# Seven block products in two batches instead of four, and two mask pairs of GpSimd placed earlier, in an attention and mixture-of-experts kernel

## The chip, the cores and the metric

The program runs on 1 core of one Trainium2 chip. The metric is the device time of one execution in microseconds (us), lower is better. The engines are named as the profile names them: PE is TensorE (PEld its weight loads, which run beside the matmuls), DVE is VectorE, ACT is ScalarE, POOL is GpSimd, SP is SyncE, which issues the transfers.

## The reference

Three stages, one after the other: attention that keeps the 32 largest scores of a row, a mixture of 8 experts whose gates come from a Sinkhorn iteration, and a dense layer with a Mish-like activation. All data are float32.

```python
# attention: batch 2, 8 heads, 576 rows, head dimension 64
scores = scale * np.matmul(q, k.transpose(0, 1, 3, 2))
kth = np.partition(scores, -top_k, axis=-1)[..., -top_k:-top_k + 1]
scores = np.where(scores >= kth, scores, -1000000000.0)
attn = np.exp(scores - np.max(scores, axis=-1, keepdims=True))
attn = attn / (np.sum(attn, axis=-1, keepdims=True) + 1e-09)
x = np.matmul(attn, v)                      # becomes 1152 tokens x 512
# mixture: all 8 experts for every token, P from 8 Sinkhorn rounds
for e in range(E):
    h = np.maximum(x @ w1[e], 0.0)          # 512 -> 1024
    out += P[:, e:e + 1] * (h @ w2[e])      # 1024 -> 512
# dense layer, 512 -> 2048 -> 512
h = x @ w_in
sp = np.where(h > 20.0, h, np.log1p(np.exp(np.minimum(h, 20.0))))
y = (h * np.tanh(sp)) @ w_out
```

## The kernel before

Every engine's program is written out by hand, in its own order; engines meet by semaphores alone (`wait_ge` before an instruction, `then_inc` behind it). An engine takes its instructions strictly in the order written, so a wait holds up everything behind it on that engine. Matrix products with float32 precision are made of three products of a high and a low part (`_hi`, `_lo`): ACT copies out the high part, POOL or DVE subtracts it from the value for the low one.

**Attention (the first 200 us or so).** The 1152 rows are 9 tiles T of 128 rows, each with 8 heads h; "(1,1)" below is tile 1, head 1. For a head PE computes scores, ACT copies them to `s_sb` (4 buffers, by h % 4), DVE finds the 32 largest in four rounds of MAX8 and MATCH_REPLACE8 on two heads in turn (`pair_masked`), ACT computes the exponentials into `e_sb`, and the mask sets to zero what is below the 32nd value. In tiles 0 and 1 (but for (1,0)), and for odd heads of tile 2, the mask is made by POOL (`mask(T, h)`, L2279 and L2282: a compare and a multiplication), otherwise by DVE (L1761). PE then transposes the masked `e_sb` (`probs_transposed`, L799), and multiplies it by v (`attend`, L814 and L819). PE's order in a tile is for each head h: the transposes of head h - 4 (the heads 4 to 7 of the tile before for h < 4), the scores of h, then other work: key and query transposes, score rows of a parked tile (L789), and steps of the first experts (L959 and L966 for the first one, L934 up and L947 down afterwards). Once half of the heads of a tile are done, DVE computes the reciprocals of the row sums (`rinv`), and POOL normalises the four heads (`normalised(T, half)`, L2153, into `xn`); PE transposes `xn` (L829) for the experts. POOL's order of these calls is written out by hand at the end of its program.

**Block products (627 to 1001 us).** From expert 2 on, the second and the third block of tokens (384 each, HALF 0 and 1 here) share one Strassen-like scheme for the up projection: a pair p of 128-wide chunks of the hidden layer (4 pairs for an expert, 6 experts, 24 pairs numbered g) takes 7 block products instead of 8. A product is 6 matmuls of 384 columns (L1166); products go to two PSUM banks in turn (`HB_BANK` is "even", `HB_BANK + 1` is "odd"), and a bank is free again once its value was read. DVE adds the products up to the four hidden blocks (`hidden_pair`, L1934 to L1953, values in `m_r`), ACT takes the first product out of its bank (L1316, `m_r<-ps`), applies the relu and writes the high parts, DVE the low ones (L1922). The down projection of a pair is 36 matmuls of 512 columns (L1105, `down_pair`); it runs while the next pair's products are made, as a generator `downs` from which `products` takes a quarter behind products 2, 4, 6 and 7 (24 matmuls in quarters of 6 for the first pair):

```python
if n % 2 == 0 or n == PRODUCTS:
    while given[0] < count * ((n + 1) // 2) // ((PRODUCTS + 1) // 2):
        next(downs)
        given[0] += 1
```

Beside this ACT and POOL split the next pair's weights (`split_down`, `split_up`, `split_sums`; `down_lo`, `up_lo`, `sums_lo`), and at the first pair of an expert DVE adds the last expert's six output tiles to `acc` (L1908), three behind product 4 and three at the end.

**Dense layer (from 1001 us).** PE alternates up steps (L1233) and down steps (L1289); its first transposes of `acc` (`x2_transposed`, L1223) use the same two banks as the products did.

Of the kernel before, what the change touches and what calls it, by code (L numbers as in the profile page):

```python
# [11 lines left out]
def build(nc, q, k, v, w_gate, w1, w2, w_in, w_out, spill, out):  # L12
# [64 lines left out]
    with ctx:  # L77
# [3 lines left out]
        def sem(name):  # L81
            return ctx.enter_context(nc.semaphore(name))
# [65 lines left out]
        X2_BANKS = [HB_BANK + 1, HB_BANK, HB_BANK + 1] + [YB_BANK + t for t in range(PASSES[0] - BLK)]  # L148
# [41 lines left out]
        prod, s1_done, s2_done, s3_done = sem("prod"), sem("s1_done"), sem("s2_done"), sem("s3_done")  # L190
        c_done, hs_hi, hs_lo = sem("c_done"), sem("hs_hi"), sem("hs_lo")
# [238 lines left out]
        PRODUCTS = 7  # L430
# [3 lines left out]
        def number(e, p):  # L434

            return NP * (e - FROM) + p
# [260 lines left out]
        def _(pe):  # L702
# [421 lines left out]
            def down_pair(e, p):  # L1124
# [5 lines left out]
                for chunk, half in ((0, 0), (1, 0), (0, 1), (1, 1)) if in_order else ((0, 0), (1, 1), (0, 1), (1, 0)):  # L1130
                    pe.wait_ge(hs_lo, 4 * number(e, p) + {(0, 0): 1, (1, 1): 2, (0, 1): 3, (1, 0): 4}[chunk, half])
# [15 lines left out]
            def products(e, p, downs, count):  # L1147
# [15 lines left out]
                def product(n, bank, xs, ws):  # L1163
# [5 lines left out]
                    if n % 2 == 0 or n == PRODUCTS:  # L1169
                        while given[0] < count * ((n + 1) // 2) // ((PRODUCTS + 1) // 2):  # L1170
                            next(downs)
                            given[0] += 1
# [82 lines left out]
            pe.wait_ge(c_done, 4 * PAIRS - 1)  # L1255
# [52 lines left out]
        def _(act):  # L1308
# [306 lines left out]
            def hidden_pair(e, p, following=True):  # L1615
# [5 lines left out]
                copy(m_r[:, 0, 0:BT], ps[:, HB_BANK, 0:BT]).then_inc(s1_done, 1)  # L1621
                split_down(e, p)
# [6 lines left out]
                nc.scalar.activation(hidden_of(h_hi, p, 1, 1), m_r[:, 3, 0:BT], ACT.Relu).then_inc(hs_hi, 1)  # L1629
                act.wait_ge(c_done, 4 * g + 3)  # L1630
                nc.scalar.activation(hidden_of(h_hi, p, 0, 1), m_r[:, 2, 0:BT], ACT.Relu).then_inc(hs_hi, 1)
# [103 lines left out]
        def _(dve):  # L1735
# [176 lines left out]
            def hidden_pair(e, p):  # L1912
# [3 lines left out]
                h11, u2, u3, h22 = (m_r[:, i, 0:BT] for i in range(4))  # L1916
# [12 lines left out]

                dve.wait_ge(prod, PRODUCTS * g + 2)  # L1930
                dve.wait_ge(s1_done, g + 1)
# [14 lines left out]
                v_.tensor_tensor(h22, even, u3, ALU.add).then_inc(c_done, 1)  # L1946
                v_.tensor_tensor(u2, even, u2, ALU.add).then_inc(s2_done, 1)
                dve.wait_ge(prod, PRODUCTS * g + 6)
                v_.tensor_tensor(u3, odd, u3, ALU.add).then_inc(c_done, 1)
                low(2, 1, 1, h22)  # L1950
                dve.wait_ge(prod, PRODUCTS * g + 7)
                dve.wait_ge(s2_done, 2 * g + 2)
                v_.tensor_tensor(u2, even, u2, ALU.add).then_inc(c_done, 1)  # L1953
# [3 lines left out]
                low(3, 0, 1, u3)  # L1957
# [180 lines left out]
        def _(pool):  # L2138
# [166 lines left out]
            normalised(0, 0, reused=False)  # L2305
            normalised(0, 1, reused=False)
            mask(1, 1)
# [6 lines left out]
            normalised(1, 0)  # L2314
            normalised(1, 1)
            mask(2, 1)
# [77 lines left out]
```

## Time and profile before

| | |
|---|---|
| median of 3 runs | 1223.32 us (1222.39 to 1223.55) |
| profiled execution | 1223.74 us, of which its span (first to last instruction) 1221.2 us |
| PE busy | 1187.4 us, 97% of the span |
| DVE busy | 871.3 us, 71% |
| ACT busy | 684.6 us, 56% |
| POOL busy | 649.7 us, 53% |
| granted TensorE clock, mean | 0.990 of 2.4 GHz |

How to read it: the profile is one execution, so its stretches add up to its own 1223.74 us, which is 0.42 us above the median. PE is busy nearly all the time, and its matmuls are pipelined, each one starting before the one ahead has ended; so "busy" hides small losses between matmuls, and the starts of successive matmuls say more than their durations. Where PE does wait, the profile names the instruction that released it.

### The profile page before, as it was taken

The numbers are of one execution on the slowest core, as the hardware profiler recorded it, in microseconds if no ns is written. First come the engines' busy times: TensorE is split into PE (matmuls) and PEld (weight loads), VectorE is DVE, ScalarE is ACT, GpSimd is POOL, SyncE is SP. The second block draws the span as 40 slices with busy tenths as digits, with TensorE's granted clock in tenths as the row PEclk, the third lists the DMA queues.
The fourth block names the chain that finished last, engine by engine and source line by source line (L and its number), as shares of the span: only waits on it lengthen the run. The fifth ranks groups of instructions, "written<-read, shape, count | busy, mean of one in ns | idle before, by whom it ended". The sixth has DMA issues, their size and how long they took to land.

```text
span 1221.2 us, 19517 instructions
## 1 busy us (share of the span) xinstructions
PE 1187.4 (97%) x6644; PEld 1063.7 (87%) x6644; DVE 871.3 (71%) x1551; ACT 684.6 (56%) x1228; POOL 649.7 (53%) x402
## 2 busy tenths in 40 slices
PE   6789999999999999999999999999999999999998
PEld 5677889999999998899888998899888988998877
DVE  7989997989888961456756555655565647887876
ACT  7767766667777764442343333333333337888776
POOL 4866966566565668753487666666666630000000
PEclk8989999999999999999999999999999999999999
DMA  8124334232342323332232232212222122222230
GB/s 181 27 78 129 124 107 146 84 122 92 116 127 88 113 89 103 121 112 70 88 119 95 69 95 69 87 60 94 69 89 74 43 65 85 70 70 87 87 129 35
DMA packets 148391, 113.15 MB, mean 93 GB/s; under 512 B 30689, under 2 KB 122849, under 8 KB 148321
## 3 DMA queue, kind: packets, MB, share of 16 engines
q1 hardware_dynamic: 148320, 112.24, 29.3%
q8 instruction: 41, 0.67, 0.2%
q14 instruction: 30, 0.24, 0.1%
HBM read 105.14 MB, written 7.08 MB: 92 GB/s over the span
## 4 chain that ended last, share of the span: by engine, by line
PE 90%; DVE 5%; POOL 2%; issue 2%; ACT 0%; DMA 0%; POOLq 0%; DVEq 0%
PE ps L1105 17%; PE ps L934 16%; PE ps L947 15%; PE ps L1166 14%; PE ps L1289 8%; PE ps L1233 8%; PE ps L819 4%; DVE top L1765 2%; DVE work L1767 2%; PE ps L799 2%; PE ps L763 2%; POOL s_sb L2279 1%; PE ps L814 1%; POOL e_sb L2282 1%; POOL w_lo L2198 0%
## 5 line engine op out<-in xcount | busy, mean ns | idle before, releaser
L2198 POOL TENSOR_TENSOR w_lo<-w_raw,w_hi 128x1024 fp32r<-128x1024 f32 x90 | 219.9, 2443 | 131.8 <-ACT w_hi L1316 68.4
L1316 ACT ACTIVATE w_hi<-w_raw 128x1024 fp32r<-128x1024 f32 (+1 forms) x172 | 179.8, 1046 | 0.4 <-DMA w_raw<-in_k 0.4
L1765 DVE MAX8 top<-work 128x8 f32<-128x576 f32 x216 | 152.4, 747 | 0.0
L934 PE MATMUL ps<-x_hi,w_hi 128*128 128x384 f32 (+3 forms) x384 | 128.7, 335 | 1.1 <-POOL x_lo L2193 1.0
L934 PE MATMUL ps<-x_hi,w_lo 128*128 128x384 f32 (+3 forms) x384 | 127.4, 332 | 0.0
L934 PE MATMUL ps<-x_lo,w_hi 128*128 128x384 f32 (+3 forms) x384 | 127.3, 331 | 0.0
L1105 PE MATMUL ps<-w_hi,h_lo 128*128 128x512 f32 x296 | 117.1, 396 | 0.0
L1105 PE MATMUL ps<-w_lo,h_hi 128*128 128x512 f32 x296 | 116.9, 395 | 0.0
L1105 PE MATMUL ps<-w_hi,h_hi 128*128 128x512 f32 x296 | 115.3, 390 | 0.0
L1767 DVE MATCH_REPLACE8 work<-top,work 128x576 f32<-128x576 f32 x144 | 105.9, 743 | 0.0
L1922 DVE SCALAR_TENSOR_TENSOR h_lo<-m_r,h_hi 128x384 fp32r<-128x384 f32 x96 | 94.2, 999 | 14.5 <-ACT h_hi L1624 14.2
L2205 POOL TENSOR_TENSOR ha_lo<-h_f,ha_hi 128x384 fp32r<-128x384 f32 (+1 forms) x72 | 71.8, 997 | 53.0 <-ACT ha_hi L1445 52.8
L2241 POOL TENSOR_TENSOR w_lo<-w_raw,w_hi 128x1024 fp32r<-128x1024 f32 x24 | 57.7, 2404 | 63.8 <-ACT w_hi L1316 63.8
L2230 POOL TENSOR_TENSOR w_lo<-w_raw,w_hi 128x1024 fp32r<-128x1024 f32 x24 | 57.7, 2405 | 54.3 <-ACT w_hi L1316 54.3
L947 PE MATMUL ps<-w_hi,ha_hi 128*128 128x512 f32 x208 | 83.7, 403 | 1.2 <-POOL ha_lo L2205 1.2
L947 PE MATMUL ps<-w_hi,ha_lo 128*128 128x512 f32 x208 | 82.1, 395 | 0.0
L947 PE MATMUL ps<-w_lo,ha_hi 128*128 128x512 f32 x208 | 81.8, 393 | 0.0
L934 PEld LDWEIGHTS ps<-x_hi,w_hi 128*128 128x128 f32 x384 | 72.2, 188 | 4.8 <-POOL x_lo L2193 2.3
L934 PEld LDWEIGHTS ps<-x_lo,w_hi 128*128 128x128 f32 x384 | 72.2, 188 | 2.1
L934 PEld LDWEIGHTS ps<-x_hi,w_lo 128*128 128x128 f32 x384 | 72.2, 188 | 1.3
L1444 ACT ACTIVATE h_f<-ps 128x384 f32<-128x384 f32 (+1 forms) x72 | 34.4, 477 | 64.9 <-PE ps L934 64.7
L819 PE MATMUL ps<-vones,pT 128*128 128x65 f32 (+1 forms) x640 | 69.9, 264 | 0.0
(212 smaller groups left out, 3270.7 us busy)
## 6 DMA issues: line engine op xcount, KB each, us to landing
w_raw<-in_moe_w SPq DMA_DIRECT2D x288, 256.0 KB, 2.9
w_raw<-in_moe_w_in SPq DMA_DIRECT2D x32, 256.0 KB, 2.7
w_raw<-in_moe_w_out SPq DMA_DIRECT2D x32, 256.0 KB, 2.9
spill<-y_out SPq DMA_DIRECT2D x5, 768.0 KB, 4.3
y_in<-spill SPq DMA_DIRECT2D x5, 768.0 KB, 4.4
vones<-in_v SPq DMA_DIRECT2D x8, 256.0 KB, 5.9
q_parts<-in_q SPq DMA_DIRECT2D x8, 256.0 KB, 4.0
out<-acc SPq DMA_DIRECT2D x8, 256.0 KB, 2.6
```

The source lines that it names most:

```text
L819: last = nc.tensor.matmul(ps[r:r + n, O_BANK, O_COL + a * DV:O_COL + (a + 1) * DV], pT[:, a, c, r:r + n], vones[:, b, c, h - 1 + a, :], st ...
L934: last = nc.tensor.matmul(ps[:, bank, 0:w], wt[:, s, 0, c * P:(c + 1) * P], xt[:, c, token:token + w], start=(n == 0), stop=(n == len(term ...
L947: last = nc.tensor.matmul(ps[:, bank + t, 0:DM], ht(t * P), wt[:, s, 1, :], start=(first and n == 0), stop=(final and n == 2))
L1105: yield nc.tensor.matmul(ps[:, YB_BANK + t, 0:DM], ht, wt[:, s, 1, :], start=(start and n == 0), stop=(stop and n == 2))
L1166: last = nc.tensor.matmul(ps[:, bank, 0:BT], wt[:, c * P:(c + 1) * P], xt[:, c, :], start=(i == 0), stop=(i == len(terms) - 1))
L1233: last = nc.tensor.matmul(ps[:, h2_bank(u), 0:w], wt[:, F % RING, 0, c * P:(c + 1) * P], xt[:, c, token:token + w], start=(n == 0), stop=( ...
L1289: last = nc.tensor.matmul(ps[:, bank, 0:DM], hidden2(ht, F, t * P, P), wt[:, F % RING, 1, :], start=(f == 0 and n == 0), stop=(f == NF2 - ...
L1316: return nc.scalar.activation(dst, src, ACT.Copy)
L1765: last = v_.max(top[:, b, op // 2, :], src)
L1767: last = v_.match_replace(work[:, par, :], top[:, b, op // 2, :], src, LOWEST)
L1922: v_.scalar_tensor_tensor(out=hidden_of(h_lo, p, chunk, half), in0=h, scalar=0.0, in1=hidden_of(h_hi, p, chunk, half), op0=ALU.max, op1=AL ...
L2198: g_.tensor_tensor(w_lo[:, s, :, :].rearrange("p a n -> p (a n)"), w_raw[:, s, :, :].rearrange("p a n -> p (a n)"), w_hi[:, s, :, :].rearr ...
```

## The change

Two edits, independent of each other. The first is in the block products: the downs are taken in two halves, behind products 4 and 7, instead of in quarters behind 2, 4, 6 and 7, so products 1 to 4 and 5 to 7 follow each other. ACT copies the second product out of its bank into `m_d` (a new semaphore `s0_done` tells of it), as it did with the first one, and DVE's first sum reads that copy. The order of the products and of the hidden blocks changes with it (5 is now the old 6, 6 the old 5; the hidden block (0,1) comes second), and the banks of the last ones swap, so that the first transposes behind (`X2_BANKS`) swap too. The second edit is in POOL's order: in tiles 1 and 2 the mask of head 1 now stands between the two calls of `normalised`, no longer behind both.

```diff
-                    if n % 2 == 0 or n == PRODUCTS:
-                        while given[0] < count * ((n + 1) // 2) // ((PRODUCTS + 1) // 2):
+                    if n in (FIRST, PRODUCTS):
+                        while given[0] < (count // 2 if n == FIRST else count):
                             next(downs)
                             given[0] += 1
...
-                    pe.wait_ge(c_done, 4 * g)
+                    pe.wait_ge(s2_done, 2 * g)
                 product(1, HB_BANK, x(0, X_1), w(0, 0))
                 pe.wait_ge(t_lo_done, g + 1)
+                if not begin:
+                    pe.wait_ge(c_done, 4 * g)
...
                 product(2, HB_BANK + 1, x2, t(T2))
                 pe.wait_ge(s1_done, g + 1)
                 product(3, HB_BANK, x(2, X_1), w(0, 2))
-                pe.wait_ge(s2_done, 2 * g + 1)
+                pe.wait_ge(s0_done, g + 1)
...
                 product(4, HB_BANK + 1, x3, t(T3))
+                pe.wait_ge(s3_done, g + 1)
+                product(5, HB_BANK + 1, x(2, X_2), t(T4))
                 pe.wait_ge(c_done, 4 * g + 1)
-                product(5, HB_BANK, x1, t(T1))
-                pe.wait_ge(s3_done, g + 1)
-                product(6, HB_BANK + 1, x(2, X_2), t(T4))
-                pe.wait_ge(s2_done, 2 * g + 2)
-                product(7, HB_BANK, x4, w(1, 2))
+                product(6, HB_BANK, x1, t(T1))
+                pe.wait_ge(c_done, 4 * g + 2)
+                product(7, HB_BANK + 1, x4, w(1, 2))
...
                 copy(m_r[:, 0, 0:BT], ps[:, HB_BANK, 0:BT]).then_inc(s1_done, 1)
+                act.wait_ge(prod, PRODUCTS * g + 2)
+                act.wait_ge(s2_done, 2 * g)
+                copy(m_d[:, 0, 0:BT], ps[:, HB_BANK + 1, 0:BT]).then_inc(s0_done, 1)
                 split_down(e, p)
...
-                v_.tensor_tensor(u2, odd, h11, ALU.add).then_inc(s2_done, 1)
+                v_.tensor_tensor(u2, m_d[:, 0, 0:BT], h11, ALU.add).then_inc(s2_done, 1)
                 dve.wait_ge(prod, PRODUCTS * g + 3)
                 v_.tensor_tensor(h11, even, h11, ALU.add).then_inc(c_done, 1)
-                low(1, 0, 0, h11)
                 dve.wait_ge(prod, PRODUCTS * g + 4)
                 dve.wait_ge(s2_done, 2 * g + 1)
-                v_.tensor_tensor(u3, odd, u2, ALU.add).then_inc(s3_done, 1)
+                v_.tensor_tensor(h22, odd, u2, ALU.add).then_inc(s3_done, 1)
+                low(1, 0, 0, h11)
...
-                v_.tensor_tensor(h22, even, u3, ALU.add).then_inc(c_done, 1)
+                v_.tensor_tensor(h12, odd, h22, ALU.add).then_inc(c_done, 1)
...
             normalised(0, 0, reused=False)
+            mask(1, 1)
             normalised(0, 1, reused=False)
-            mask(1, 1)
...
             normalised(1, 0)
+            mask(2, 1)
             normalised(1, 1)
-            mask(2, 1)
```

How the edits move instructions. PE at the first pair inside the loop over experts, before: the end of product 2 (weights `t_hi`, `t_lo`), then the first downs (L1105).

```order
L1166 MATMUL ps<-x_hi,t_hi 128x384
L1166 MATMUL ps<-x_lo,t_hi 128x384
L1166 MATMUL ps<-x_hi,t_lo 128x384
L1127 ISA
L1131 ISA [waits w_lo_done]
L1136 ISA [waits hs_lo]
L1105 MATMUL ps<-w_hi,h_hi 128x512 [waits yb_added]
L1105 MATMUL ps<-w_lo,h_hi 128x512
```

The same place of PE in the change, where the lines are one further down (L1167 is a product's matmul).

```order
L1167 MATMUL ps<-x_hi,t_hi 128x384
L1167 MATMUL ps<-x_lo,t_hi 128x384
L1167 MATMUL ps<-x_hi,t_lo 128x384
L1167 MATMUL ps<-x_hi,w_hi 128x384 [waits s1_done]
L1167 MATMUL ps<-x_lo,w_hi 128x384
L1167 MATMUL ps<-x_hi,w_lo 128x384
```

Behind product 2 there now stands product 3, which waits for ACT's copy of product 1 and had a quarter of the downs ahead of it before.

POOL behind the first two halves of normalised rows, before: `xn` twice, then the mask of (1,1) (L2279 and L2282), then the low parts of queries.

```order
L2153 TENSOR_TENSOR xn<-o_sb,rinv 128x256 [waits r_inv] x2
L2279 TENSOR_SCALAR s_sb<-s_sb,top 128x576 [waits e_ready,topk]
L2282 TENSOR_TENSOR e_sb<-e_sb,s_sb 128x576 [waits chosen]
L2158 TENSOR_TENSOR q_parts<-q_parts 128x8x64 [waits q_high]
```

The same place of POOL in the change, where the lines are five further down.

```order
L2158 TENSOR_TENSOR xn<-o_sb,rinv 128x256 [waits r_inv]
L2284 TENSOR_SCALAR s_sb<-s_sb,top 128x576 [waits e_ready,topk]
L2287 TENSOR_TENSOR e_sb<-e_sb,s_sb 128x576 [waits chosen]
L2158 TENSOR_TENSOR xn<-o_sb,rinv 128x256 [waits r_inv]
L2163 TENSOR_TENSOR q_parts<-q_parts 128x8x64 [waits q_high]
```

The compare and the multiplication of the mask have moved ahead of the second `xn`, and with it ahead of that one's wait for `r_inv`; in tile 2 the same happens to the mask of (2,1).

## Rows read from the trace of the kernel before

**Rows 1.** Stretches: length, busy us (instructions) of PE, PEld, DVE, ACT, POOL, clock, DMA.

```profile
64.30:68.56 4.26, 0.00 (x1) 0.00 (x1) 4.22 (x11) 1.75 (x3) 3.77 (x4) 0.93 0.41 138
68.56:77.91 9.35, 8.76 (x52) 8.29 (x52) 9.35 (x21) 4.95 (x12) 8.01 (x6) 0.67 0.01 2
85.55:105.09 19.54, 19.54 (x148) 17.43 (x148) 19.14 (x42) 12.89 (x30) 9.38 (x6) 1.00 0.40 126
124.88:164.45 39.57, 38.87 (x281) 35.92 (x281) 37.62 (x75) 29.68 (x63) 32.98 (x22) 1.00 0.31 99
660.00:990.00 330.00, 330.00 (x1641) 296.98 (x1640) 187.65 (x276) 114.30 (x168) 213.15 (x124) 1.00 0.24 78
```

**Rows 2.** What PE waited for, whole run: us in total, times, longest.

```profile
PE ps L799 <- POOL e_sb L2282: 9.7, 6, 4.3
```

**Rows 3.** PE in order of time, 68 to 125 us: start, us, instruction, [idle before].

```profile
68.56 1.11 PE L799 MATMUL ps<-ident,e_sb 128*128 128x128 f32 x4 [4.26 <-POOL e_sb L2282]
79.04 0.60 PE L799 MATMUL ps<-ident,e_sb 128*128 128x128 f32 x4
112.74 0.66 PE L799 MATMUL ps<-ident,e_sb 128*128 128x128 f32 x4 [1.44 <-POOL e_sb L2282]
124.88 0.50 PE L947 MATMUL ps<-w_hi,ha_hi 128*128 128x512 f32 x1 [1.19 <-POOL ha_lo L2205]
```

**Rows 4.** POOL in order of time, 60 to 113 us.

```profile
60.91 1.12 POOL L2153 TENSOR_TENSOR xn<-o_sb,rinv 128x256 f32<-128x256 f32 x1 [2.92 <-DVE rinv L1776]
64.70 0.61 POOL L2153 TENSOR_TENSOR xn<-o_sb,rinv 128x256 f32<-128x256 f32 x1 [2.67 <-DVE rinv L1776]
65.30 1.72 POOL L2279 TENSOR_SCALAR s_sb<-s_sb,top 128x576 f32<-128x576 f32 x1
67.10 1.40 POOL L2282 TENSOR_TENSOR e_sb<-e_sb,s_sb 128x576 f32<-128x576 f32 x1
...
72.72 1.41 POOL L2282 TENSOR_TENSOR e_sb<-e_sb,s_sb 128x576 f32<-128x576 f32 x1
...
105.09 1.11 POOL L2153 TENSOR_TENSOR xn<-o_sb,rinv 128x256 f32<-128x256 f32 x1 [4.60 <-DVE rinv L1776]
```

**Rows 5.** ACT in order of time, 59 to 86 us.

```profile
59.09 0.78 ACT L1403 ACTIVATE e_sb<-s_sb,negmax 128x576 f32<-128x576 f32 x1
...
84.79 0.66 ACT L1316 ACTIVATE s_sb<-ps 128x576 f32<-128x576 f32 x1
```

**Rows 6.** DVE in order of time, 59 to 86 us.

```profile
59.13 1.42 DVE L1765 MAX8 top<-work 128x8 f32<-128x576 f32 x2
...
85.55 0.76 DVE L1765 MAX8 top<-s_sb 128x8 f32<-128x576 f32 x1 [3.77 <-ACT s_sb L1316]
```

**Rows 7.** Stretches of PE alone: one pair, its product 7, product 2, a quarter of downs.

```profile
687.12:702.83 15.71, 15.71 (x80) 1.00 0.21 67
699.68:700.74 1.07, 1.07 (x7) 1.00 0.58 173
688.18:689.22 1.04, 1.04 (x7) 1.00 0.00 0
689.22:691.30 2.08, 2.08 (x10) 1.00 0.00 0
```

**Rows 8.** The chain that ended last: start, us, line and count (all of 512 columns).

```profile
568.52 3.42 PE ps L947 x15
...
1145.44 2.72 PE ps L1233 x12
...
1172.93 2.94 PE ps L1233 x12
```

**Rows 9.** ACT's copy of product 1 and DVE's sum behind product 5, in the next pair.

```profile
704.09 0.49 ACT L1316 ACTIVATE m_r<-ps 128x384 f32<-128x384 f32 x1 [1.94 <-PE ps L1166]
712.46 0.56 DVE L1946 TENSOR_TENSOR m_r<-ps,m_r 128x384 f32<-128x384 f32 x1 [2.01 <-PE ps L1166]
```

More of the change, by code:

```diff
@@ L147, in build @@
         HB_BANK, YB_BANK = 0, 2
-        X2_BANKS = [HB_BANK + 1, HB_BANK, HB_BANK + 1] + [YB_BANK + t for t in range(PASSES[0] - BLK)]
+        X2_BANKS = [HB_BANK, HB_BANK + 1, HB_BANK] + [YB_BANK + t for t in range(PASSES[0] - BLK)]
         Y2_BANKS = ((2, 3, 5, 6, 7), (4, 5, 2, 3))
@@ L190, in build @@
         prod, s1_done, s2_done, s3_done = sem("prod"), sem("s1_done"), sem("s2_done"), sem("s3_done")
+        s0_done = sem("s0_done")
         c_done, hs_hi, hs_lo = sem("c_done"), sem("hs_hi"), sem("hs_lo")
@@ L429, in build @@
         PAIRS = (E - FROM) * NP
-        PRODUCTS = 7
+        PRODUCTS, FIRST = 7, 4
         X_1, X_2 = slice(BT, 2 * BT), slice(2 * BT, 3 * BT)
@@ L1130, in down_pair @@
                 for chunk, half in ((0, 0), (1, 0), (0, 1), (1, 1)) if in_order else ((0, 0), (1, 1), (0, 1), (1, 0)):
-                    pe.wait_ge(hs_lo, 4 * number(e, p) + {(0, 0): 1, (1, 1): 2, (0, 1): 3, (1, 0): 4}[chunk, half])
+                    pe.wait_ge(hs_lo, 4 * number(e, p) + {(0, 0): 1, (0, 1): 2, (1, 1): 3, (1, 0): 4}[chunk, half])
                     hi, lo = hidden_of(h_hi, p, chunk, half), hidden_of(h_lo, p, chunk, half)
@@ L1254, in _ @@
             (u0, token0, _, width0), (u1, token1, _, width1) = units_of(0)
-            pe.wait_ge(c_done, 4 * PAIRS - 1)
+            pe.wait_ge(s2_done, 2 * PAIRS)
             x2_transposed(0)
@@ L1628, in hidden_pair @@
                 act.wait_ge(c_done, 4 * g + 2)
-                nc.scalar.activation(hidden_of(h_hi, p, 1, 1), m_r[:, 3, 0:BT], ACT.Relu).then_inc(hs_hi, 1)
+                nc.scalar.activation(hidden_of(h_hi, p, 0, 1), m_r[:, 3, 0:BT], ACT.Relu).then_inc(hs_hi, 1)
                 act.wait_ge(c_done, 4 * g + 3)
-                nc.scalar.activation(hidden_of(h_hi, p, 0, 1), m_r[:, 2, 0:BT], ACT.Relu).then_inc(hs_hi, 1)
+                nc.scalar.activation(hidden_of(h_hi, p, 1, 1), m_r[:, 2, 0:BT], ACT.Relu).then_inc(hs_hi, 1)
                 act.wait_ge(c_done, 4 * g + 4)
@@ L1915, in hidden_pair @@
                 g = number(e, p)
-                h11, u2, u3, h22 = (m_r[:, i, 0:BT] for i in range(4))
+                h11, u2, h22, h12 = (m_r[:, i, 0:BT] for i in range(4))
                 even, odd = ps[:, HB_BANK, 0:BT], ps[:, HB_BANK + 1, 0:BT]
@@ L1928, in add @@
                         add_tile(e - 1, i)
-                dve.wait_ge(prod, PRODUCTS * g + 2)
-                dve.wait_ge(s1_done, g + 1)
+                dve.wait_ge(s0_done, g + 1)
                 if not (begin and p == 0):
                     dve.wait_ge(hs_lo, 4 * g)
-                v_.tensor_tensor(u2, odd, h11, ALU.add).then_inc(s2_done, 1)
+                v_.tensor_tensor(u2, m_d[:, 0, 0:BT], h11, ALU.add).then_inc(s2_done, 1)
                 dve.wait_ge(prod, PRODUCTS * g + 3)
                 v_.tensor_tensor(h11, even, h11, ALU.add).then_inc(c_done, 1)
-                low(1, 0, 0, h11)
                 dve.wait_ge(prod, PRODUCTS * g + 4)
                 dve.wait_ge(s2_done, 2 * g + 1)
-                v_.tensor_tensor(u3, odd, u2, ALU.add).then_inc(s3_done, 1)
+                v_.tensor_tensor(h22, odd, u2, ALU.add).then_inc(s3_done, 1)
+                low(1, 0, 0, h11)
                 if not begin:
@@ L1945, in hidden_pair @@
                 dve.wait_ge(s3_done, g + 1)
-                v_.tensor_tensor(h22, even, u3, ALU.add).then_inc(c_done, 1)
+                v_.tensor_tensor(h12, odd, h22, ALU.add).then_inc(c_done, 1)
+                dve.wait_ge(prod, PRODUCTS * g + 6)
+                v_.tensor_tensor(h22, even, h22, ALU.add).then_inc(c_done, 1)
                 v_.tensor_tensor(u2, even, u2, ALU.add).then_inc(s2_done, 1)
-                dve.wait_ge(prod, PRODUCTS * g + 6)
-                v_.tensor_tensor(u3, odd, u3, ALU.add).then_inc(c_done, 1)
-                low(2, 1, 1, h22)
+                low(2, 0, 1, h12)
                 dve.wait_ge(prod, PRODUCTS * g + 7)
                 dve.wait_ge(s2_done, 2 * g + 2)
-                v_.tensor_tensor(u2, even, u2, ALU.add).then_inc(c_done, 1)
+                v_.tensor_tensor(u2, odd, u2, ALU.add).then_inc(c_done, 1)
                 if begin:
@@ L1956, in hidden_pair @@
                     add(1)
-                low(3, 0, 1, u3)
+                low(3, 1, 1, h22)
                 low(4, 1, 0, u2)
```

## The prediction

> **What bounds the kernel now.** I read the stretches first, for the stage that each edit touches. In the pair loop PE is busy for all of 330 us out of 330, while DVE, ACT and POOL work 188, 114 and 213 us of it [rows 1]: there only a change in PE's own stream counts, as long as no new wait comes up. In the attention stage it is the other way round: at 64.30 PE stands still for 4.26 us, and in the 9.35 us behind that its granted clock is 0.67 on average, that is, mostly at 1.2 of its two levels of 1.2 and 2.4 GHz [rows 1]. The list of PE's waits, which I read second, has one large entry, for POOL's masked `e_sb`: 9.7 us in 6 waits [rows 2]. Then PE in order of time: the 4.26 us end at 68.56, another such wait of 1.44 us ends at 112.74, and one of 1.19 us for POOL's `ha_lo` at 124.88 [rows 3]. From 124.88 to 164.45 PE misses only 0.70 us [rows 1], so it is the bound from there on, and what it gains before 124.88 reaches the end. Last I read POOL, ACT and DVE around 60 us for what the mask of (1,1) really waits for. POOL ends the first half of normalised rows at 62.03, then idles 2.67 us until DVE has the second half's `rinv`, and makes the mask only from 65.30 to 68.50 [rows 4]. The mask's own inputs had long been there: the exponentials at 59.87 [rows 5], the 32nd value at 60.55, when the MAX8 pair that began at 59.13 ended [rows 6]. So PE, at 68.56, waits for an instruction that was queued behind a wait of something else.
>
> **The POOL edit, step by step.** Compare and multiplication take 3.2 us (65.30 to 68.50) [rows 4]. Put at 62.03 they end at 65.24, and PE starts the transposes of (1,1) at 65.3 instead of 68.56: 3.26 us earlier. The second half of `xn` then ends at 65.85 instead of 65.31; PE needs it only for transposes that come after scores and query transposes, so its 0.5 us are hidden. Behind it POOL's low parts of queries come about 1.4 us earlier.
>
> The second step is the clock. PE's wait shrinks from 4.26 to 1.0 us. Behind the waits of 1.44 and 1.19 us at 112.74 and 124.88 the clock stays at 1.00 [rows 1, 3], so I take it to stay up here too. The 9.35 us up to 77.91 at 0.67 are then worth 9.35 x 0.67 = 6.3 us, and PE is at that place at about 71.6; 1.1 us more bring it to where it stood at 79.04, in front of the transposes of (1,2). Here it meets the next mask, which ends at 74.13 [rows 4] and does not move, since it waits for DVE. So PE stands at 74.2 instead of 79.04, 4.85 us ahead, with 1.5 us of slack in it.
>
> The third step is DVE. At 85.55 it has waited 3.77 us for the scores of (1,7), which ACT copied from 84.79 to 85.45, behind PE [rows 5, 6]. With PE 4.85 us ahead they are there at 80.6, before DVE asks for them at 81.78, so the 3.77 us vanish and DVE's later results, `rinv` among them, come 3.77 us earlier.
>
> The fourth step is tile 2. PE is busy without a gap from 85.55 to 105.09 [rows 1] and up to 111.30, where the 1.44 us wait for the mask of (2,1) begins [rows 3]; less 4.85 that is 106.45. POOL's first half of tile 1's rows starts at 105.09 - 3.77 = 101.3 and takes 1.1 us [rows 4]; the mask behind it ends at 105.65. So this wait goes too, and PE is 4.85 + 1.44 = 6.3 us ahead. The wait at 124.88 stays: `ha_lo` hangs on POOL's `x_lo`, that on ACT's copy of x, and that on PE's own transposes of `xn`, so the whole chain moves by the same 6.3 us. DVE's masks for the heads of tile 2, 3.77 us earlier, are still ahead of PE, as (2,2) shows by the same arithmetic. Value: **-6.3 us**. Bounds: 0, if a later wait gives all back; and from above all 9.7 us of [rows 2].
>
> **The block product edit.** First what it takes away. A product right behind downs takes 1.07 us, one behind another product 1.04; nine downs behind products take 2.08 us, 0.231 each [rows 7], while 12 matmuls of 512 columns in a steady stretch take 2.72, 0.227 each [rows 8]. So each change from one kind to the other costs PE something: 0.03 us on the products' side and, counting 18 downs as 2.08 + 9 x 0.227 = 4.12 against 2 x 2.08, 0.04 us on the downs' side. Two of four such rounds go in a pair: 2 x 0.07 = 0.14 us, of its 15.71 [rows 7]. The stretch of 15 downs at 3.42 us [rows 8] would give more, 0.07 on the downs' side and 0.20 in a pair; products alone give 0.06. I take 0.14, since it uses the slower rate of the two. 23 pairs: **-3.2 us**, between -1.4 and -4.6; the first pair, with 24 downs, gains next to nothing.
>
> The Trainium skill has a rule that speaks against any gain here: "TensorE: Matmul & The Clock Gate", in Part 1 under "Wait - 56ns, not 53.3ns?", says that warm back-to-back matmuls start N / 2.4 GHz plus about 2.5 ns apart, whatever stood before. By it a pair would be 42 x 162.5 + 36 x 215.8 ns = 14.6 us (an estimate from that page) in either order, and the edit worth nothing. The row has 15.71 us, so on this chip the streams do not run at that rule, and I go by the rows.
>
> What it adds: one copy of ACT, 0.49 us a pair [rows 9], on an engine that is busy a third of the stage; nothing on DVE or POOL. The extra copy puts `split_down` about 1.1 us later on ACT, but the sum that lets it go on to `split_up` comes about 2 us earlier, since product 3 no longer stands behind a quarter of downs; POOL, which idles a third of the stage, ends its part for the next pair sooner, not later. DMA: the loads follow POOL's low parts, so they shift with these and nothing is added.
>
> What gets tighter: three waits of PE now look at results of the product before last. ACT's copy starts 0.19 us behind its product (702.83 + 1.07 to 704.09) and takes 0.49 [rows 9], so it is done 0.68 us behind; the next product but one is due 1.04 us behind, its first weight load some 0.17 us (one matmul) sooner, at 0.87. The same holds for products 3 and 4. Product 7 waits for DVE's sum behind product 5, which by the analogous row starts 0.18 us behind (that product ends 2 x (1.07 + 1.04) + 2 x 2.08 + 1.07 us after 702.83, at 712.28) and takes 0.56 [rows 9]: 0.74 against 0.87. Room of 0.1 to 0.2 us, so I cost these waits at nothing; if a wait does come late, the up steps at 1172.93, which wait for DVE, show its price: 2.94 instead of 2.72 us, 0.22 each [rows 8]. Queued behind such a wait is all of PE.
>
> Sum: -6.3 - 3.2 = -9.5 us. The profiled execution took 1223.74 us, so 1214.2; the median of the runs is 0.4 lower: **1213.8**.
>
> **The rivals.** *The clock falls all the same.* Around 66 to 75 us PE still has three short pauses. If the clock goes to 1.2 GHz there as it did, the stretch takes its 9.35 us again and not 6.3, so PE's lead shrinks by 3.1 to 1.7 us; tile 2's 1.44 us come on top: -3.1 instead of -6.3, so 1217.0. Against it: shorter waits left the clock alone in rows 3.
>
> *Order is worth nothing on PE.* If the small losses belong to something else (a product behind four others may not stay at 1.04), the first edit gives 0 and the POOL edit alone 1217.0. For it the skill's rule, against it [rows 7].
>
> *Product 7 waits in each pair.* DVE's sum has the least room. 24 x 0.22 = 5.3 us back: 1219.1.
>
> *Slower: the copies come too late.* ACT's second copy is issued behind two waits, product 2 and the last use of `m_d`. If PE sees the three results later than their turn in each pair, 24 x 3 x 0.22 = 15.8 us come back, and the sum is +6.3: 1229.6. It decides from a lateness of 9.5 / 72 = 0.13 us per wait, that is, if these results take some 0.3 us longer than [rows 9] say. Nothing in the trace shows that.
>
> *The POOL edit gives its lead back.* If DVE, whose lead is smaller, becomes the bound of tile 2, 3.77 of the 6.3 us remain: 1216.3.
>
> **How the numbers follow.** Chances: the forecast 0.55; the clock 0.15; order worth nothing 0.09; product 7 late 0.08; lead given back 0.08; copies late 0.05. 0.2% is 2.4 us, about what a measurement of this kernel can tell from no change. All cases but the last are faster by more than that, with some allowance for two of them at once (the clock and product 7 together give 1222.3): faster 0.91, same 0.04, slower 0.05. The range goes from 1212.3 (the upper bound of the product edit, 1.4 us more) to 1219.2, which takes in all single rivals but the slower one.
>
> **What the profile of the changed kernel would show.** PE's wait for `e_sb` near 65 us about 1.0 us long and none in tile 2; the clock at 1.00 from 65 to 80; DVE without the 3.77 us wait; PE at the first L947 at about 118.6 instead of 124.88, and at the first block product 6.3 us earlier than at 627.1. A pair would take 15.57 us, with no idle time of PE between products. I am wrong if PE shows gaps ahead of products 3, 4 or 7, if the clock falls behind 65 us, or if a wait for masks by DVE appears in tile 2 or 3.

## The result, and the profile of the changed kernel

The changed kernel took 1215.91 us (median of 6 runs, 1215.25 to 1216.04) against 1223.28 us for the kernel before (6 runs, 1222.28 to 1223.55): a ratio of 0.9941, 95% interval 0.993 to 0.9951. It is 7.4 us faster where 9.5 us were forecast. The profiled execution took 1215.87 us. Its page gives the span, and the busy time of each engine:

```profile
span 1214.1 us, 19552 instructions
PE 1182.4 (97%) x6644; PEld 1061.5 (87%) x6644; DVE 893.9 (74%) x1551; ACT 696.0 (57%) x1252; POOL 658.1 (54%) x402
```

The stretches of the changed kernel, to be laid beside [rows 1] (length, then busy us and instructions of PE, PEld, DVE, ACT, POOL, then granted clock and DMA):

```profile
64.00:66.00 2.00, 1.21 (x11) 0.97 (x10) 1.97 (x5) 1.91 (x6) 1.68 (x3) 1.00 1.03 337
68.00:74.00 6.00, 5.19 (x46) 4.68 (x44) 6.00 (x12) 3.01 (x9) 2.40 (x2) 1.00 0.00 0
74.00:76.00 2.00, 1.21 (x10) 1.21 (x11) 2.00 (x5) 0.98 (x2) 2.00 (x2) 1.00 0.04 8
80.00:120.00 40.00, 36.95 (x273) 32.24 (x271) 39.93 (x82) 29.22 (x66) 28.75 (x19) 1.00 0.46 141
651.49:667.07 15.58, 15.58 (x80) 14.09 (x78) 9.47 (x13) 5.93 (x9) 10.61 (x6) 1.00 0.47 151
```

The clock stays at 1.00 where it was at 0.67 on average. The last row is one steady pair: 15.57 us from first product to first product, PE busy throughout, as forecast. The new thing is DVE in the fourth row: 39.93 busy of 40 us.

What PE waited for, whole run (us in total, times, longest), beside [rows 2]:

```profile
PE ps L800 <- POOL e_sb L2287: 6.4, 5, 2.8
PE ps L948 <- POOL ha_lo L2210: 2.2, 2, 1.7
PE ps L742 <- ACT p_rest L1319: 1.3, 2, 0.9
```

And PE in order of time (start, us, instruction, wait ahead of it), beside [rows 3]:

```profile
65.04 0.66 PE L800 MATMUL ps<-ident,e_sb 128*128 128x128 f32 x4 [0.79 <-POOL e_sb L2287]
...
74.79 0.66 PE L800 MATMUL ps<-ident,e_sb 128*128 128x128 f32 x4 [1.01 <-POOL e_sb L2287]
...
106.93 0.60 PE L800 MATMUL ps<-ident,e_sb 128*128 128x128 f32 x4
...
109.11 0.66 PE L742 MATMUL ps<-ident,q_parts 128*128 128x128 f32 x4 [0.95 <-ACT p_rest L1319]
...
120.16 0.50 PE L948 MATMUL ps<-w_hi,ha_hi 128*128 128x512 f32 x1 [1.72 <-POOL ha_lo L2210]
```

Read the starts against those of before: PE is 3.5 us ahead at 65.04 (68.56), 4.25 at 74.79 (79.04), 5.8 at 106.93 (112.74), and 4.7 at 120.16 (124.88). At the first block product, 623.03 us against 627.14, 4.1 us are left. From there to the first transposes behind the pairs it is 371.1 us against 374.1, 3.0 less. So inside the spans the product edit gave about what was forecast (3.2) and the POOL edit 4.1 instead of 6.3 us; the span is 7.1 us shorter, and the other 0.8 us between the two profiled times lie outside the spans. Most of these come with the product edit: time less span is 1.75 to 1.85 us in every run of a kernel that has it, and 2.2 to 2.6 us in the runs of the kernel before and of that with the masks alone. The forecast had nothing for this, and no trace shows what it is.

Where did 2.2 us go? POOL first, from 60 us on, as in [rows 4] (the last two rows are for later):

```profile
60.67 1.12 POOL L2158 TENSOR_TENSOR xn<-o_sb,rinv 128x256 f32<-128x256 f32 x1 [2.91 <-DVE rinv L1782]
61.78 1.72 POOL L2284 TENSOR_SCALAR s_sb<-s_sb,top 128x576 f32<-128x576 f32 x1
63.58 1.40 POOL L2287 TENSOR_TENSOR e_sb<-e_sb,s_sb 128x576 f32<-128x576 f32 x1
65.30 0.61 POOL L2158 TENSOR_TENSOR xn<-o_sb,rinv 128x256 f32<-128x256 f32 x1 [0.32 <-DVE rinv L1782]
...
123.13 2.37 POOL L2203 TENSOR_TENSOR w_lo<-w_raw,w_hi 128x1024 fp32r<-128x1024 f32 x1
125.46 1.24 POOL L2210 TENSOR_TENSOR ha_lo<-h_f,ha_hi 128x256 fp32r<-128x256 f32 x1
```

The mask (lines 2284 and 2287) stands where the 2.67 us of idle time were, and yet the second half of the rows waits for `rinv` once more. DVE, with the second half's sums of tile 0 and of tile 1, and a mask of its own in tile 2:

```profile
64.02 0.99 DVE L1780 TENSOR_SCALAR rsum<-o_sb 128x4 f32<-128x4 f32 x1
65.04 0.18 DVE L1782 RECIPROCAL rinv<-rsum 128x4 f32<-128x4 f32 x1
...
104.69 1.01 DVE L1780 TENSOR_SCALAR rsum<-o_sb 128x4 f32<-128x4 f32 x1
...
123.55 2.57 DVE L1767 SCALAR_TENSOR_TENSOR e_sb<-s_sb,top,e_sb 128x576 f32<-128x576 f32 x1
```

In the kernel before DVE's same two additions, of 4 numbers a partition:

```profile
64.25 0.16 DVE L1774 TENSOR_SCALAR rsum<-o_sb 128x4 f32<-128x4 f32 x1
...
108.43 0.16 DVE L1774 TENSOR_SCALAR rsum<-o_sb 128x4 f32<-128x4 f32 x1
```

In the changed kernel they are six times as long, and the first ends at 65.01, 0.03 us behind POOL's multiplication (64.98). Before, POOL stood idle there, since it was waiting for just this result. DVE loses 0.83 and 0.85 us, in a stage in which it has no idle time left to lose. The Trainium skill has this in "SBUF — State Buffer", "Who interferes with whom": `tensor_scalar` can run in a mode that takes the port pair which VectorE shares with GpSimd, and whoever issues second blocks until the other's instruction has ended. The end at 65.01 agrees with it.

This collision isn't all. The lead had grown to 5.8 us at 106.93, and 0.6 us of it came back at 109.11, where PE waits for ACT's `p_rest`. The same place of PE in the kernel before, and in a run of the next section in which no addition is held up (the one with two reciprocals):

```profile
114.36 0.66 PE L741 MATMUL ps<-ident,q_parts 128*128 128x128 f32 x4 [0.34 <-ACT p_rest L1316]
...
108.50 0.66 PE L742 MATMUL ps<-ident,q_parts 128*128 128x128 f32 x4 [0.95 <-ACT p_rest L1319]
```

This wait is 0.94 to 0.96 us in every profile with mask (2,1) moved, with the additions or without them, and 0.33 or 0.34 in all the others. ACT there, first in the changed kernel, then in the kernel before:

```profile
107.35 1.06 ACT L1319 ACTIVATE w_hi<-w_raw 128x1024 fp32r<-128x1024 f32 x1
108.77 0.28 ACT L1319 ACTIVATE p_rest<-ps 128x128 f32<-128x128 f32 x1
...
113.54 0.60 ACT L1316 ACTIVATE pT<-ps 128x512 f32<-128x512 f32 x1 [0.94 <-PE ps L803]
114.03 0.27 ACT L1316 ACTIVATE p_rest<-ps 128x128 f32<-128x128 f32 x1
```

Before, ACT stood waiting for PE's transposes; now PE comes earlier, and ACT's copies of what it transposed are queued behind a weight split (`w_hi`). Two more waits follow, for `ha_lo`: 1.72 instead of 1.19 us at 120.16, and one at 153.01 that the kernel before doesn't have. Ahead of the first of them DVE's mask and a split of POOL collide:

```profile
112.69 1.28 DVE L1767 SCALAR_TENSOR_TENSOR e_sb<-s_sb,top,e_sb 128x576 f32<-128x576 f32 x1
...
113.31 2.92 POOL L2203 TENSOR_TENSOR w_lo<-w_raw,w_hi 128x1024 fp32r<-128x1024 f32 x1
...
153.01 0.50 PE L948 MATMUL ps<-w_hi,ha_hi 128*128 128x512 f32 x1 [0.52 <-POOL ha_lo L2210]
```

The split takes 2.36 to 2.42 us where it has no such neighbour. The long split and both longer waits are in all six profiles with mask (2,1) moved and the additions kept, and in none of the others; what leads to the wait at 153.01 I did not follow. So the 2.2 us are about 0.6 at the mask of (1,2), 0.6 behind ACT's split and 0.5 at each `ha_lo`.

### The profile page after: what moved, and what is told of

Same layout as the page of the kernel before. It is cut to its first block, busy times and chain, and to the rows that moved or that the text cites. A ratio compares the mean times of both kernels' runs of the same rounds, so it can differ in the third digit from the quotient of the medians.

```text
span 1214.1 us, 19552 instructions
## 1 busy us (share of the span) xinstructions
PE 1182.4 (97%) x6644; PEld 1061.5 (87%) x6644; DVE 893.9 (74%) x1551; ACT 696.0 (57%) x1252; POOL 658.1 (54%) x402
## 4 chain that ended last, share of the span: by engine, by line
PE 87%; DVE 11%; issue 2%; ACT 0%; POOL 0%; DMA 0%; DVEq 0%
PE ps L1106 17%; PE ps L935 15%; PE ps L948 15%; PE ps L1167 14%; PE ps L1292 8%; PE ps L1236 8%; DVE top L1771 5%; DVE work L1773 5%; PE ps L820 3%; PE ps L800 2%; PE ps L764 2%; PE ps L815 1%; PE ps L1048 0%; PE ps L1226 0%; PE ps L751 0%
## 5 line engine op out<-in xcount | busy, mean ns | idle before, releaser
L2203 POOL TENSOR_TENSOR w_lo<-w_raw,w_hi 128x1024 fp32r<-128x1024 f32 x90 | 219.2, 2435 | 130.5 <-ACT w_hi L1319 67.0
L1928 DVE SCALAR_TENSOR_TENSOR h_lo<-m_r,h_hi 128x384 fp32r<-128x384 f32 x96 | 115.7, 1207 | 1.2
L2246 POOL TENSOR_TENSOR w_lo<-w_raw,w_hi 128x1024 fp32r<-128x1024 f32 x24 | 58.0, 2417 | 108.0 <-ACT w_hi L1319 108.0
L820 PEld LDWEIGHTS ps<-vones,pT 128*128 128x128 f32 (+1 forms) x640 | 69.5, 185 | 0.0
```

The lines of the kernel that those rows point to most:

```text
L820: last = nc.tensor.matmul(ps[r:r + n, O_BANK, O_COL + a * DV:O_COL + (a + 1) * DV], pT[:, a, c, r:r + n], vones[:, b, c, h - 1 + a, :], st ...
L1928: v_.scalar_tensor_tensor(out=hidden_of(h_lo, p, chunk, half), in0=h, scalar=0.0, in1=hidden_of(h_hi, p, chunk, half), op0=ALU.max, op1=AL ...
L2203: g_.tensor_tensor(w_lo[:, s, :, :].rearrange("p a n -> p (a n)"), w_raw[:, s, :, :].rearrange("p a n -> p (a n)"), w_hi[:, s, :, :].rearr ...
```

## The experiments

One execution can be up to a microsecond ahead of another before either edit acts: DVE's first `rinv` of tile 0 lies between 59.50 and 60.90 us in the runs below (60.65 in the kernel before). So for the POOL edit I give "PE's lead" as the start of the first block product against 627.14 us, less what DVE was ahead at that `rinv`; the changed kernel has 4.11 - 0.24 = 3.9 us. (Where the additions are left out the first `rinv` comes 0.2 us earlier by that alone, and the lead is up to 0.2 us more than I give.) The lead is counted from one execution, and a slow one: its span was 1221.2 us, while the runs of the kernel before beside the groups have median spans of 1220.1 to 1220.2. So leads can be compared with each other, but as gains over the kernel before they may be 1 us too large. The kernel before had medians of 1222.56, 1222.56 and 1222.6 us beside the three groups of four runs (first four, next four, last four).

**Each edit alone.** First the changed kernel with the masks where they were:

```diff
-            mask(1, 1)
             normalised(0, 1, reused=False)
+            mask(1, 1)
...
-            mask(2, 1)
             normalised(1, 1)
+            mask(2, 1)
```

> The changed kernel with the two masks put back to where the kernel before has them on POOL. Theory (the two edits lie in different stages and add up): the loop over pairs is 3.0 us shorter as in the changed kernel, all before 627 us is as before, 1220.2 us. Rival (part of the 7.4 us comes from an interplay, for instance from the second copy on ScalarE in the stage ahead): more than 0.6 us away from 1220.2 us.

Measured: 1218.84 us (ratio 0.997, 0.9957 to 0.9982), 3.7 us faster where 3.0 were due. By its number, 1.4 us under 1220.2, the rival's condition is met, but no interplay is needed for it. The kernel before was itself 0.7 us faster in this group than the 1223.28 that the theory went by. And of the 3.7 us 0.6 lie outside the spans: the median span is 1217.05 us against 1220.1, 3.05 less where 3.0 were due. The pair is 15.57 us, as in the changed kernel. In the profile the first block product already lies at 626.11, though nothing before it is changed: the stretch at half clock behind 66 us was shorter in this execution (granted clock 0.81 from 66 to 75 us; 0.62 in the kernel before and in the run with mask (2,1) alone). So a microsecond of this stage is a matter of the execution.

The other way round, the kernel before with only the masks moved:

```diff
+            mask(1, 1)
             normalised(0, 1, reused=False)
-            mask(1, 1)
...
+            mask(2, 1)
             normalised(1, 1)
-            mask(2, 1)
```

> The kernel before with only the two masks moved on POOL. Theory: PE reaches the first block product 4.1 us earlier and nothing is given back behind it, 1219.2 us. Rival (the block loop takes part of the lead back when its products are in the old order): 1220 us or above. VectorE's two row sums that lie beside a POOL mask (near 64 and 105 us) take about 1.0 us here too, if the mask's place is what lengthens them.

Measured: 1219.78 us (1218.95 to 1221.27; ratio 0.9978, 0.9968 to 0.9988), 2.8 us faster. The addition took 0.99 and 1.01 us here as well. PE's lead in the profiled execution, which took 1221.27 us, is only 2.4 us, and its stretches show a second reason (columns as in those of the changed kernel):

```profile
68.00:74.00 6.00, 5.33 (x47) 4.82 (x45) 6.00 (x13) 2.96 (x9) 2.25 (x2) 1.00 0.00 0
74.00:76.00 2.00, 1.06 (x5) 1.06 (x6) 2.00 (x5) 0.61 (x1) 2.00 (x2) 0.67 0.00 0
76.00:78.00 2.00, 2.00 (x11) 2.00 (x10) 2.00 (x6) 1.45 (x4) 1.92 (x2) 0.50 0.03 8
```

Behind the wait of 1.02 us that ends at 74.94 the clock falls to 1.2 GHz for some 3 us. In the changed kernel the same wait of 1.01 us left it alone. So neither expectation is met as it stands: the loop gives nothing back (374.1 us, as before), the clock does, in this execution, the slowest of the nine. Alone the two edits gave 3.7 and 2.8 us, together 7.4 and, in a second group, 5.8: they add up as far as this can be measured, and by these medians the POOL edit is worth some 2 to 4 us.

**The addition on DVE taken away.** In the changed kernel, and then in the kernel before, the reciprocal reads the sums in place:

```diff
-                v_.tensor_scalar(rsum[:, hs], o_sb[:, hs, D], EPS, None, ALU.add).then_inc(r_sum, 1)
-                dve.wait_ge(r_sum, 2 * T + half + 1)
-                v_.reciprocal(rinv[:, hs], rsum[:, hs]).then_inc(r_inv, 1)
+                v_.reciprocal(rinv[:, hs], o_sb[:, hs, D]).then_inc(r_inv, 1)
```

> The changed kernel in which the reciprocal reads the row sums where they lie, so that the small addition of 1e-9 ahead of it on VectorE is left out. Theory (the two additions that a POOL mask stretches from 0.16 to 1.0 us are what VectorE loses, and it bounds this stage): VectorE is 0.8 us earlier behind 64 us and 1.7 us earlier behind 105 us, the first block product comes 1.2 to 1.9 us earlier, 1214.2 us. Rival 1 (VectorE's loss costs nothing, since PE's own waits for ScalarE's p_rest and POOL's ha_lo hold the rest back): 1215.5 to 1216 us. Rival 2 (any small VectorE instruction is held up there, so the reciprocal now takes the 0.8 us): 1215.5 to 1216 us as well, and the reciprocal shows 0.9 us instead of 0.1 to 0.2 near 64 us.

> The same edit made to the kernel before, where POOL stands idle during the two additions and each takes 0.16 us. Theory (the gain in the changed kernel is the collision, not the work left out): within 0.5 us of the kernel before, 1222.9 us. Rival (the additions cost as much without a mask beside them): 1.2 us or more faster, 1222 us or below.

Measured in the changed kernel: 1213.17 us (1212.17 to 1213.4; ratio 0.9921, 0.9908 to 0.9935), PE's lead 6.5 us, 2.6 more than in the changed kernel, where 1.2 to 1.9 were due. The reciprocal at 63.82, inside POOL's multiplication (63.38 to 64.79), took 0.17 us: it isn't held up, as the same section of the Trainium skill has it for one input from SBUF outside that mode. So both rivals fall. But the control missed: the kernel before gained 1.8 us (1220.8 us; ratio 0.9987, 0.9978 to 0.9996), not 0.5 at most, and its rival's condition is met. At its first block product it is 2.6 us ahead; 1.15 of these were there at its first reciprocal (0.2 of them by the addition left out), the other 1.5 count. The additions, two in each tile, cost something without a mask beside them too. Of the 2.6 us that PE's lead gained in the changed kernel that leaves about 1.1 for the collision, a difference of differences that can't carry much, so these two runs don't tell the collision from the work left out.

**The addition replaced by a reciprocal.** This keeps the work and changes only its kind:

```diff
-                v_.tensor_scalar(rsum[:, hs], o_sb[:, hs, D], EPS, None, ALU.add).then_inc(r_sum, 1)
+                v_.reciprocal(rsum[:, hs], o_sb[:, hs, D]).then_inc(r_sum, 1)
                 dve.wait_ge(r_sum, 2 * T + half + 1)
-                v_.reciprocal(rinv[:, hs], rsum[:, hs]).then_inc(r_inv, 1)
+                v_.reciprocal(rinv[:, hs], o_sb[:, hs, D]).then_inc(r_inv, 1)
```

> The changed kernel in which a reciprocal of the same size stands in the place of the small addition (1e-9 is not added, the first reciprocal's output is not used). VectorE has as many instructions and as long ones as in the changed kernel. Theory (a POOL mask holds up the addition, not a reciprocal): both reciprocals take 0.17 to 0.18 us near 64 and 104 us and the time is 1.3 to 2.2 us under the changed kernel. Rival (what helped in the run without the addition was only its work and its place in the queue): within 0.4 us of the changed kernel.

Beside it ran the changed kernel:

> The changed kernel itself once more, to stand beside the next three: 7.4 us under the kernel before, so about 1215.5 us where before gives 1222.9 us.

DVE in the run with two reciprocals:

```profile
64.20 0.17 DVE L1780 RECIPROCAL rsum<-o_sb 128x4 f32<-128x4 f32 x1
64.41 0.18 DVE L1782 RECIPROCAL rinv<-o_sb 128x4 f32<-128x4 f32 x1
...
104.07 0.17 DVE L1780 RECIPROCAL rsum<-o_sb 128x4 f32<-128x4 f32 x1
```

POOL's multiplication beside the first of them:

```profile
63.77 1.41 POOL L2287 TENSOR_TENSOR e_sb<-e_sb,s_sb 128x576 f32<-128x576 f32 x1
```

Measured: 1214.52 us (1213.63 to 1215.05) against 1216.8 us (1214.9 to 1217.59) for the changed kernel, 2.3 us less; in the profiles PE's lead is 5.3 against 3.8 us, 1.5 more. The changed kernel missed its own expectation: it was 5.8 us under the kernel before here, not 7.4, with three of its six runs at 1217.56 to 1217.59. Held against the 7.4 us of its first runs, the 8.0 us of the two reciprocals are only 0.6 more. The rival (within 0.4 us) falls by the leads and by the medians of this group: with as many instructions of the same length it is the kind of instruction under POOL's mask that costs. The two ratios to the kernel before, 0.9929 (0.9916 to 0.9941) and 0.9948 (0.9935 to 0.9962), overlap a little, so the size is known only to lie between 0.6 and 2.3 us.

This run also shows what is left of the forecast's path without the collision. PE was 4.9 us ahead at the mask of (1,2) (74.17, forecast 4.85) and 6.4 at the one of (2,1):

```profile
106.32 0.60 PE L800 MATMUL ps<-ident,e_sb 128*128 128x128 f32 x4
...
113.20 0.39 PE L935 MATMUL ps<-x_hi,w_hi 128*128 128x256 f32 x1 [0.74 <-POOL x_lo L2198]
```

From there 0.6 us came back at `p_rest` (above) and 0.4 at `x_lo`, for which PE waits 0.74 us and waited 0.34 before; POOL took 1.67 instead of 1.27 us for it, and began it beside DVE's mask (111.22 to 112.02).

**One mask at a time**, in the changed kernel. First (1,1) alone, then (2,1) alone:

```diff
-            mask(2, 1)
             normalised(1, 1)
+            mask(2, 1)
```

> The changed kernel with mask (2,1) put back behind the second half of the rows, so that only mask (1,1) is moved. Theory: the addition near 104 us takes 0.16 us again, (1,1) brings PE 3.5 to 4.2 us at (1,2), and of that 3 us are left at the first block product: 1216.5 us. Rival (the moved mask (2,1) is worth nothing or costs, since its collision takes back what it brings): the same time as the changed kernel or less.

```diff
-            mask(1, 1)
             normalised(0, 1, reused=False)
+            mask(1, 1)
```

> The changed kernel with mask (1,1) put back, so that only mask (2,1) is moved. Theory: PE waits 4 to 6 us for e_sb near 65 us and the clock is at half for a stretch behind it, as in the kernel before; the addition near 108 us takes 1.0 us; the first block product comes 0.5 to 1.5 us earlier than without the POOL edit: 1219.0 us. Rival (the second mask carries most of the gain, as PE's queue behind tile 2 goes on from it): 1217 us or below.

Measured: 1216.54 us (0.9946, 0.9933 to 0.9958) with mask (1,1) alone and 1219.23 us (0.9968, 0.9956 to 0.998) with (2,1) alone. PE's leads are 3.5 and 0.2 us (0.5 to 1.5 was expected for the second), and both masks together have 3.8 to 3.9. By its number the rival of the first run is met: with (1,1) alone the time is no longer than the changed kernel's 1216.8 in this group. The additions follow the masks. DVE's second one with mask (2,1) put back:

```profile
105.06 0.15 DVE L1780 TENSOR_SCALAR rsum<-o_sb 128x4 f32<-128x4 f32 x1
```

And with mask (2,1) alone moved:

```profile
108.33 1.02 DVE L1780 TENSOR_SCALAR rsum<-o_sb 128x4 f32<-128x4 f32 x1
```

So mask (1,1) carries nearly all, and (2,1) adds 0.4 us by the leads, nothing by the medians. With (2,1) moved DVE is held up once more later: its own mask at 123.55 in the changed kernel (above) takes 2.57 us, beside POOL's `split_lo` from 123.13 to 125.50 and `ha_lo`, which takes 1.24 us. The same mask takes 1.37 us (123.08) with mask (2,1) put back, and 0.80 (121.60) in the run with two reciprocals.

**The second mask without the collision**: the additions left out as above, with both masks moved, and with (1,1) alone moved, that is, with the first diff of the part before as well:

> The changed kernel without the two small additions, once more, to stand beside the next one: 9.4 us under the kernel before, 1213.2 us.

> The same, with mask (2,1) put back, so that only mask (1,1) is moved and no addition can be held up. Theory (the moved mask (2,1) brought nothing in the changed kernel because its collision on VectorE took its gain back): without the collision the mask is worth 1 to 1.5 us, so this run is that much slower than the one with both masks, 1214.5 us. Rival (PE's wait that it removes comes back further on whatever VectorE does): within 0.4 us of the one with both.

Measured: 1212.46 us (1212.13 to 1213.36; ratio 0.992, 0.9907 to 0.9934) and 1214.4 us (1213.54 to 1214.49; 0.9933, 0.992 to 0.9947). The second mask is worth 1.9 us by the medians and 1.0 by PE's leads (6.4 and 5.4), not the rival's 0.4 or less. So in the changed kernel, where 0.4 is left by the leads, the collision takes more than half of its worth away. The rival is right in part: PE's wait for the mask is 1.46 us with (1,1) alone, and of these 0.6 come back at `p_rest` without any collision. The version with both masks moved and no additions is the fastest of all, 10.1 us under the kernel before in this group and 9.4 in the first; the 1e-9 that it doesn't add is far below the last digit of sums of 32 exponentials.

**Down steps in four and in seven batches.** The products' new order and ScalarE's second copy stay; only the hand-out is changed, here as in the kernel before:

```diff
-                    if n in (FIRST, PRODUCTS):
-                        while given[0] < (count // 2 if n == FIRST else count):
+                    if n % 2 == 0 or n == PRODUCTS:
+                        while given[0] < count * ((n + 1) // 2) // ((PRODUCTS + 1) // 2):
```

and for seven batches:

```diff
-                    if n in (FIRST, PRODUCTS):
-                        while given[0] < (count // 2 if n == FIRST else count):
+                    if True:
+                        while given[0] < count * n // PRODUCTS:
```

> The changed kernel, its products in the new order and ScalarE's second copy kept, but the 36 down steps given in quarters behind products 2, 4, 6 and 7. Theory (each change from products to downs and back costs PE 0.07 us): a steady pair takes 15.71 us instead of 15.57 us and the time is 3.2 us above the changed kernel, 1219.3 us. Rival (the gain came from the order of the products or the second copy): the pair stays at 15.57 us, 1216.1 us.

> The changed kernel with down steps behind each of the seven products, 5, 5, 5, 5, 5, 5 and 6, so the two streams change over seven times in a pair instead of two times. Theory: 5 times 0.07 us more in a pair, 15.92 us, and 23 times that, 8 us above the changed kernel, 1224.2 us. Rival (the price is not one of the changes of stream): the pair stays under 15.75 us, 1220 us or below.

Stretches of PE alone in the changed kernel (length, PE busy, clock, DMA): four products, then 18 downs.

```profile
651.49:655.68 4.19, 4.19 (x26) 1.00 0.48 159
655.68:659.80 4.12, 4.12 (x19) 1.00 0.67 220
```

With four batches: a pair, a quarter of the downs, the single product 7.

```profile
641.64:657.35 15.71, 15.71 (x80) 1.00 0.18 58
643.75:645.83 2.08, 2.08 (x11) 1.00 0.28 75
650.01:651.08 1.07, 1.07 (x8) 1.00 0.00 0
```

With seven: a pair, five downs, the product behind them.

```profile
651.46:667.21 15.75, 15.75 (x79) 1.00 0.48 150
652.50:653.65 1.15, 1.15 (x6) 1.00 0.00 0
653.65:654.72 1.07, 1.07 (x7) 1.00 0.00 0
```

Four batches measured 1219.15 us (1217.93 to 1220.66; ratio 0.9971, 0.9962 to 0.9981), and the pair is back at 15.71 us: the gain is the number of batches, not the order or the copy. Its profiled execution, 1220.48 us, is another one in which the clock fell behind the wait at 74 us (0.76 from 74 to 76, 0.50 from 76 to 78), with a lead of PE of 2.3 us. Seven batches measured 1220.42 us (1219.44 to 1223.14; ratio 0.9981, 0.9972 to 0.999) with a pair of 15.75, where one price for each round gave 15.92 and 1224.2; its rival, under 15.75 and 1220 us, is missed by a hair. So the price is not one for each change. Each of the seven products costs its 0.03 us more as before (but for product 1, 1.04), while a batch of five downs takes 1.15 us, no more than five at the 0.231 of a quarter, though it bears a whole change. What is different is that five steps end inside a tile's three; no run here tells why that is cheaper.

## Why the prediction was right and wrong

- **The product edit: right, on a price that isn't general.** 15.57 us a pair as forecast, PE without a gap, 3.0 us less over the loop (forecast 3.2). None of the three tightened waits showed, so "product 7 waits" and "the copies come too late" did not happen. "Order is worth nothing" falls as well: the pair went back to 15.71 when the batches did. But the 0.07 us for each round, worked out from batches of nine, would have made the pair 15.92 with seven batches, and it was 15.75.
- **The POOL edit, first step: right.** PE started the transposes of (1,1) 3.5 us earlier, 3.26 being forecast; 0.24 of the 3.5 are what this execution was ahead anyway.
- **Second step: the clock held, the next mask did not.** The clock stayed at 1.00 in the changed kernel, as I took it from the waits at 112.74 and 124.88 (for the first of these [rows 1] has no stretch; the trace has 1.00 from 112.74 to 124.88 too). But I had POOL's mask of (1,2) "not move, since it waits for DVE", done at 74.13 with 1.5 us of slack. DVE was late by the 0.83 us that its addition lost, and PE waited 1.01 us for that mask and was 4.25, not 4.85 us ahead at 74.79. A wait of PE at that place stood in my own sum (at the place at 72.7, the mask done at 74.13), yet I asked only of the one at 65 us what the clock would do behind it. In two of the six profiled executions with mask (1,1) moved and the additions kept it fell there, and a lead of 3.9 became 2.3 to 2.4 us. So the rival "the clock falls all the same" is part of the truth, at another place and in some executions. Both executions lie in the upper group of their kernel's runs (1221.1 to 1221.27 us, 3 of 9 with the masks alone; 1220.48 to 1220.66, 4 of 11 with four batches). Whether this is also what spreads the runs of the changed kernel (1214.9 to 1217.59 us in the second group) is only argued: no profile of a 1217.6 us run exists.
- **Third step: right.** DVE's wait of 3.77 us [rows 6] is gone. But it left DVE without any idle time, 39.93 of 40 us.
- **Fourth step: mis-sized, for two reasons.** The wait of 1.44 us went, but of the 1.44 us that I added for it 0.4 stayed. First, 0.6 us came back at `p_rest`, since PE's earlier transposes met ACT in the middle of a split; that is no collision, and I had not looked at ACT there. Second, DVE's second addition lost 0.85 us, and with it the later masks of DVE fell beside splits of POOL: PE waited 1.72 instead of 1.19 us for `ha_lo`, and 0.52 us for another one. I had said that "the whole chain moves by the same 6.3 us"; it does not: ACT's part of it stood behind a split, and POOL's behind one that DVE held up. The rival "the POOL edit gives its lead back", 3.77 of 6.3 left, was close, 3.9, though not only by DVE's smaller lead: by a collision that I didn't have on the list.

The assumption that failed first is that POOL's mask, moved into idle time of POOL, costs DVE nothing. With the collision away and the work kept PE's lead was 5.3 us; with the additions left out it was 6.4, and 1.5 in the kernel before without them. The missing 1.0 us to 6.3 in the former are the 0.6 at `p_rest` and the 0.4 at `x_lo`. That ACT's split and POOL's `x_lo` cause these two is read from the traces; no run changed them.

Some of the total is luck. The 7.4 us hold some 0.6 us from outside the spans that the forecast had not, without which it would have been further off; and 1215.91 us is nearer to the rival with the lead given back (1216.3, chance 0.08) than to the forecast (1213.8). None of my three signs of being wrong came up in the changed kernel's profile: PE had no gap in a pair, the clock held, and no wait for a mask by DVE appeared. The loss came by waits that I had not named. (The lower end of the range, 1212.3, should be 1212.4 by its own sum.)

## What to carry to other kernels

An idle stretch of an engine that waits for another's result is not free room: ask what the other is running in it, and whether the two disturb each other, above all when the one waited for has no slack. Look at the short instructions that end a wait, because there a hold-up of 0.8 us is six times their length and lies on the path. And before taking a gain of a moved wait for sure, follow it through the engine that bounds the next stage, here DVE, and through those that copy and split for it, not only through the one that waited.

## What the runs showed of the hardware

- VectorE's addition on 128x4 numbers beside a GpSimd 128x576 multiplication took 0.99 to 1.02 us instead of 0.15 or 0.16, in every profile in which the mask stood there; a reciprocal of the same size in the same place took 0.17 or 0.18.
- A GpSimd split of 128x1024 that began while VectorE's mask of 128x576 was running took 2.91 or 2.92 us, in six profiles, and 2.36 to 2.42 at the same place in the other profiles.
- The clock fell, or didn't, behind equal waits: 1.02 us ending at 74.94 and then 1.2 GHz, 1.01 us ending at 74.79 and no change.
- 512-column steps in batches of 5 cost less than batches of 9 would have it: a pair with seven changes is 0.04 us longer than one with four, where four are 0.14 longer than two.
